# First product of the first feed-forward by Strassen over pairs of token blocks, with streamed weights and y summed in DRAM

### What is the reference?

```python
# q, k, v: (8, 8, 576, 64); pool = 8
k_p = k.reshape(B, H, Sp, pool, D).mean(axis=3)
v_p = v.reshape(B, H, Sp, pool, D).mean(axis=3)
scores = scale * np.matmul(q, k_p.transpose(0, 1, 3, 2))
scores = scores - np.max(scores, axis=-1, keepdims=True)
attn = np.exp(scores)
attn = attn / (np.sum(attn, axis=-1, keepdims=True) + 1e-09)
x = np.matmul(attn, v_p)                  # regrouped to (4608, 512)
h = x @ w_in                              # w_in (512, 2048)
y = np.maximum(0.01 * h, h) @ w_out       # w_out (2048, 512)
a, b = y @ w1, y @ w2                     # w1, w2 (512, 1024)
out = (a * b @ w3) @ w_out2               # w3 (1024, 1024), w_out2 (1024, 512)
```

### Which lines change?

The main loop goes by six pairs of token blocks (three of 2 x 288 tokens, three of 2 x 480) and by groups of two 128-wide steps. The first product of a group is seven products of 6 matmuls each (`block1`), after which ScalarE and VectorE combine the four quarters in SBUF and apply the leaky maximum. The second product follows for every two groups, a "quarter" of the 16 steps (`output`): eight outputs of 12 matmuls, each copied to SBUF and stored by GpSimd's queue to y in DRAM, the first quarter's as it is, the other three with an add in the DMA. GpSimd prepares the weight sums of `w_in` and the split of `w_out`, and stores them in DRAM; both are loaded again for every pair of blocks. Four attention pairs come ahead of the main loop and 28 within it, by `HEADS`. From the tenth attention pair on, GpSimd does the pooling of keys and values, by three adds each, in place of VectorE's reductions.

The core of the diff:

```diff
-    EARLY = PAIRS + 1
-    S1 = TILES * STEPS
+    EARLY = PAIRS
+    SIZES = [288] * 3 + [480] * 3
+    HEADS = [5, 6, 6, 8, 3, 0]
+    START = [2 * sum(SIZES[:pair]) for pair in range(len(SIZES) + 1)]
+    GROUPS1 = STEPS // 2 * len(SIZES)
+    QUARTERS = GROUPS1 // 2
+    RING1 = 4
+    FIRST_Y = 2
+    POOLED = EARLY + HEADS[0]
...
+    wi_dram = nc.dram_tensor("w_in_sums_scratch", (STEPS // 2, 2, P, 1792), F32).ap()
+    wo_dram = nc.dram_tensor("w_out1_split_scratch", (STEPS // 4, KT, P, 4, 2, P), F32).ap()
...
+        fr = sb("fr", [P, 35584], F32R)
+        moving = fr[:, 0:14336].rearrange("p (i r j n) -> p i r j n", i=7, r=2, j=2)
+        ring = fr[:, 14336:23296].rearrange("p (c r i m) -> p c r i m", c=RING, r=2, i=7)
+        staged = fr[:, 21504:23296].rearrange("p (r n) -> p r n", r=2)
+        wo = fr[:, 23296:27392].rearrange("p (m f r n) -> p m f r n", m=KT, f=4, r=2)
+        wf = fr[:, 23296:27392].rearrange("p (f r n) -> p f r n", f=4, r=2)
+        gs = fr[:, 27392:35584].rearrange("p (f t r n) -> p f t r n", f=4, t=2, r=2)
...
+        def bank1(role, n):
+            return {"x": (3, 2)[n % 2], "y": 4, "z": 5}[role]
...
+        MOMENTS = ((0.0, "qk"), (0.05, "values"), (0.12, "scores"), (0.2, "shift"), (0.3, "load"), (0.34, "exp"),
+                   (0.42, "normalize"), (0.5, "turn0"), (0.6, "keys"), (0.66, "turn1"), (0.88, "pv"), (0.97, "store"))
+        def first_plan():
+            plan, n = [], EARLY
+            for pair in range(len(SIZES)):
+                units = []
+                for q in range(4):
+                    s = 4 * pair + q
+                    a, b = 2 * s, 2 * s + 1
+                    if q == 0:
+                        units += [("block", a, 0)]
+                    units += [("block", a, i) for i in range(1, 6)] + [("block", b, 0), ("block", a, 6)]
+                    units += [("block", b, i) for i in range(1, 6)] + [("out", s, 0, 0), ("block", b, 6), ("out", s, 1, 0)]
+                    if q < 3:
+                        units += [("block", a + 2, 0)]
+                    units += [("out", s, 0, 1), ("out", s, 1, 1)] + [("out", s, k, 2) for k in range(2, 8)]
+                marks = []
+                for k in range(HEADS[pair]):
+                    marks += [(108 * (k + at) / HEADS[pair], (what, n)) for at, what in MOMENTS]
+                    if pair + 1 < len(SIZES) and n + 1 == heads_stored(pair + 1):
+                        marks += [(108 * (k + 1) / HEADS[pair], ("load_x", pair + 1))]
+                    n += 1
+                if pair + 1 < len(SIZES) and not any(mark[1][0] == "load_x" for mark in marks):
+                    marks += [(4, ("load_x", pair + 1))]
+                if pair + 1 == len(SIZES):
+                    marks += [(4, ("load_y",)), (40, ("sum_y",))]
+                marks.sort(key=lambda mark: mark[0])
+                at = 0
+                for unit in units:
+                    while marks and marks[0][0] <= at:
+                        plan += [marks.pop(0)[1]]
+                    plan += [unit]
+                    at += 2 if unit[0] == "out" and unit[3] == 2 else 1
+                plan += [mark[1] for mark in marks]
+            return plan
...
+        def prep_plan():
+            plan = []
+            for q in range(4):
+                plan += [x for n in range(4 * q, 4 * q + 4) for x in (("sums", n), ("split", n))]
+                plan += [("wo", f) for f in range(4 * q, 4 * q + 4)]
+            plan += [x for n in range(2 * STEPS, 2 * STEPS + 2 * STEPS2) for x in (("sums", n - STEPS), ("split", n - STEPS))]
+            return plan + [("wf", f) for f in range(STEPS2)]
+        PREPARED = 24
...
+            def pool_keys(n):
+                pool.wait_ge(qkv_in, 4 * DMA * (n + 1))
+                pool.wait_ge(qk_turned, n)
+                add_rows(raw_k, k_sum[:, :].rearrange("p (h d) -> p h d", h=2), key_sums, n, keys_pooled)
+            def pool_values(n):
+                pool.wait_ge(qkv_in, 4 * DMA * (n + 1))
+                pool.wait_ge(pv_done, n)
+                add_rows(raw_v, v_sum[:, :, :], value_sums, n, values_pooled)
+            def store_part(s, k):
+                pair, m, t, index = s // 4, k % 4, 1 - k // 4, 8 * s + k
+                at = START[pair] + t * SIZES[pair]
+                pool.wait_ge(part_copied, index + 1)
+                to, part = y_dram[m * P:(m + 1) * P, at:at + SIZES[pair]], y_out[:, index % 3, 0:SIZES[pair]]
+                if s % 4:
+                    pool.dma_start(to, part, accum_op=ALU.add).then_inc(part_stored[index % 3], DMA)
+                else:
+                    pool.dma_start(to, part).then_inc(part_stored[index % 3], DMA)
...
+            plan = prep_plan()
+            for what, n in plan[:PREPARED]:
+                prepare(what, n)
+            at = PREPARED
+            for what, *where in first_plan():
+                if what == "out" and where[2]:
+                    store_part(where[0], where[1])
+                often = what == "block" and where[1] in (1, 3) and at < 4 * 12
+                if (what == "out" and where[2] and where[1] % 2 or often) and at < len(plan):
+                    prepare(*plan[at])
+                    at += 1
+                if what == "values" and where[0] >= POOLED:
+                    pool_values(where[0])
+                if what == "keys" and POOLED <= where[0] + 1 < ALL_PAIRS:
+                    pool_keys(where[0] + 1)
+                if what == "sum_y":
+                    sum_y(0)
...
+            def load_wi(n):
+                sp.dma_start(ring[:, n % RING1].bitcast(F32).rearrange("p r i m -> p (r i m)"), wi_dram[n // 2 % (STEPS // 2), n % 2]
+                             ).then_inc(ring_in[n % RING1], DMA)
+            def load_wo(s, m):
+                sp.dma_start(wo[:, m].bitcast(F32).rearrange("p f r n -> p (f r n)"),
+                             wo_dram[s % 4, m].rearrange("p f r n -> p (f r n)")).then_inc(wo_in[m], DMA)
...
+                if what == "block" and where[1] == 6:
+                    n = where[0]
+                    sp.wait_ge(made1_done, made1(n, 6))
+                    for m in (2 * n + RING1, 2 * n + RING1 + 1):
+                        if m < 2 * GROUPS1:
+                            if m < STEPS:
+                                sp.wait_ge(wi_stored, DMA * (m + 1))
+                            load_wi(m)
...
+            def block1(n, i):
+                pair, size = n // 8, SIZES[n // 8]
+                s_, m_, role = MADE[i]
+                if n == 0 and i == 0:
+                    pe.wait_ge(fold_copied, F2 // P)
+                if i == 0:
+                    for j in range(2):
+                        pe.wait_ge(ring_in[(2 * n + j) % RING1], DMA * ((2 * n + j) // RING1 + 1))
+                if n % 8 == 0:
+                    pe.wait_ge(x_low, 7 * pair + i + 1)
+                if i == 0 and n >= 2:
+                    pe.wait_ge(g_ready, 4 * (n - 1))
+                if i == 1 and n:
+                    pe.wait_ge(c11_added, n)
+                if i == 2 and n:
+                    pe.wait_ge(c12_added, n)
+                if i in (3, 4, 5):
+                    pe.wait_ge(made1_copied, 3 * n + i - 2)
+                if i == 6:
+                    pe.wait_ge(c22_added, n + 1)
+                dst = ps[:, bank1(role, n), 0:size]
+                for j in range(2):
+                    sh, sl = (ring[:, (2 * n + j) % RING1, r, s_, :] for r in range(2))
+                    mh, ml = (moving[:, m_, r, j, 0:size] for r in range(2))
+                    for e, (st, mv) in enumerate(((sh, mh), (sh, ml), (sl, mh))):
+                        done = pe.matmul(dst, st, mv, start=i < 3 and j == 0 and e == 0,
+                                         stop=j == 1 and e == 2, skip_group_check=True)
+                done.then_inc(made1_done, 1)
+            def output(s, k, part):
+                size, m, t, index = SIZES[s // 4], k % 4, 1 - k // 4, 8 * s + k
+                if part != 1:
+                    pe.wait_ge(wo_in[m], DMA * (s + 1))
+                    if index >= 2:
+                        pe.wait_ge(part_copied, index - 1)
+                for f in ((0, 1), (2, 3), range(4))[part]:
+                    pe.wait_ge(g_low, 4 * (2 * s + f // 2) + (3 if t else 4))
+                    wh, wl = (wo[:, m, f, r, :] for r in range(2))
+                    gh, gl = (gs[:, f, t, r, 0:size] for r in range(2))
+                    for e, (st, mv) in enumerate(((wh, gh), (wh, gl), (wl, gh))):
+                        done = pe.matmul(ps[:, k % 2, 0:size], st, mv, start=f == 0 and e == 0, stop=f == 3 and e == 2,
+                                         skip_group_check=True)
+                if part:
+                    done.then_inc(part_done, 1)
...
+            def copy_block1(n, i):
+                size = SIZES[n // 8]
+                act.wait_ge(made1_done, made1(n, (0, 2, 3)[i]))
+                if n:
```

(241 more changed lines are left out.)

480 lines of the change are left out of this document (210 added, 270 removed).

### What does the profiler show before the change?

One profiled execution on the slowest core, in us unless ns is written; L12 is line 12 of the kernel. 1 busy time (PEld: TensorE's weight loads), 2 busy tenths in 40 slices (PEclk: granted clock), 3 DMA queues, 4 the chain that ended last, 5 costly groups with the idle time before them and its releaser, 6 DMA issues.

```text
span 1551.9 us, 20652 instructions
## 1 busy us (share of the span) xinstructions
PE 1504.4 (97%) x7564; PEld 1239.2 (80%) x7564; DVE 928.6 (60%) x1351; ACT 444.9 (29%) x780; POOL 271.0 (17%) x282
## 2 busy tenths in 40 slices
PE   6979999999999999999999999999999999999999
PEld 4757777868787778787878888878898889888987
DVE  6768788787887877878863233442542534525423
ACT  3322232232322322223223232322222322323221
POOL 3868978420000000000000002002002001020000
PEclk9989999999999999999999999999999999999999
DMA  7854665542221312222211010464555475546532
GB/s 224 247 153 142 199 221 172 181 130 54 65 80 49 96 38 80 68 51 92 55 43 55 1 46 37 151 223 174 186 234 209 153 281 197 210 177 264 214 124 107
DMA packets 102060, 212.65 MB, mean 137 GB/s; under 512 B 44656, under 2 KB 48752, under 8 KB 102000
## 3 DMA queue, kind: packets, MB, share of 16 engines
q1 hardware_dynamic: 93552, 178.28, 33.8%
q0 software_dynamic: 8448, 33.56, 6.5%
HBM read 162.53 MB, written 49.28 MB: 136 GB/s over the span
## 4 chain that ended last, share of the span: by engine, by line
PE 85%; DVE 9%; issue 2%; ACT 2%; DMA 1%; SPq 0%; DVEq 0%; ACTq 0%
PE ps L578 45%; PE ps L726 23%; PE ps L747 13%; DVE att L1076 2%; PE ps L603 2%; PE ps L631 1%; ACT fr L825 1%; DVE fr L1103 1%; PE ps L590 1%; DVE g L1095 1%; DVE att L1039 1%; DVE att L1048 1%; DVE fr L1090 1%; DMA io<-x_scratch 1%; DVE att L1036 0%
## 5 line engine op out<-in xcount | busy, mean ns | idle before, releaser
L578 PE MATMUL ps<-fr 128*128 128x512 f32 x3648 | 862.5, 393 | 16.6 <-DVE fr L1090 7.9
L578 PEld LDWEIGHTS ps<-fr 128*128 128x128 f32 x3648 | 676.8, 188 | 174.5 <-issue 16.1
L726 PE MATMUL ps<-fr 128*128 128x448 f32 (+1 forms) x1680 | 352.9, 370 | 2.0 <-issue 2.0
L726 PEld LDWEIGHTS ps<-fr 128*128 128x128 f32 x1680 | 315.2, 188 | 37.2 <-issue 3.2
L747 PE MATMUL ps<-fr 128*128 128x512 f32 x864 | 199.4, 389 | 0.0
L373 POOL TENSOR_TENSOR att<-fr 128x896 f32<-128x896 f32 (+1 forms) x5 | 10.9, 2173 | 1018.5 <-DMA fr<-y_scratch 1018.5
L747 PEld LDWEIGHTS ps<-fr 128*128 128x128 f32 x864 | 162.2, 188 | 33.1
L1090 DVE TENSOR_TENSOR fr<-g,fr 128x512 fp32r<-128x512 f32 x144 | 110.2, 766 | 101.1 <-ACT fr L825 101.1
L1095 DVE TENSOR_TENSOR g<-g,ps 128x512 f32<-128x512 f32 x144 | 98.4, 683 | 117.6 <-ACT g L825 116.4
L825 ACT ACTIVATE att<-ps 128x448 f32<-128x448 f32 (+4 forms) x226 | 100.5, 460 | 218.7 <-PE ps L726 133.2
L825 ACT ACTIVATE fr<-g 128x512 fp32r<-128x512 f32 x144 | 91.0, 632 | 251.5 <-DVE g L1095 249.4
(11 more groups left out here) (68 smaller groups left out, 871.5 us busy)
## 6 DMA issues: line engine op xcount, KB each, us to landing
fr<-w_w_sums_scratch SPq DMA_DIRECT2D x80, 896.0 KB, 5.7
fr<-w_w_out_split_scratch SPq DMA_DIRECT2D x40, 512.0 KB, 8.2
w_w_sums_scratch<-fr POOLq DMA_DIRECT2D x16, 896.0 KB, 4.6
att<-in_k SPq DMA_DIRECT2D x32, 288.0 KB
att<-in_v SPq DMA_DIRECT2D x32, 288.0 KB
att<-in_q SPq DMA_DIRECT2D x64, 144.0 KB
x_scratch<-att SPq DMA_DIRECT2D x32, 288.0 KB, 2.1
io<-x_scratch SPq DMA_DIRECT2D x9, 1024.0 KB, 5.4
```

Source lines behind the costliest of these rows:

```text
L578: last = pe.matmul(dst, s_, m_, start=start and j == 0 and e == 0, stop=stop and j == len(terms) - 1 and e == 2)
L726: done = pe.matmul(dst, st, mv, start=i < 3 and j == 0 and e == 0, stop=j == 1 and e == 2, skip_group_check=True)
```

### How long did it take before?

| what | value |
|---|---|
| time, median of 3 runs | 1554.44 us (1551.18 to 1556.06) |
| time of the profiled execution | 1553.55 us |
| its span | 1551.9 us |
| busy in the span: PE / VectorE / ScalarE / GpSimd | 97% / 60% / 29% / 17% |
| mean granted TensorE clock | 0.997 |
| chain that ended last: share of PE / VectorE | 85% / 9% |
| DMA: bytes, mean rate | 212.65 MB, 137 GB/s |

### What was predicted before the run?

The prediction took TensorE as the bound where the change acts: 1554 us less 48 (33 from matmuls, 15 from the start) gave about 1506, and 22 us of TensorE waits made it 1528 us, between 1492 and 1582.

### Faster or slower?

Run time went up by 22.4%.

The kernel takes 1900.03 us (median of 4, 1899.36 to 1911.95) against 1554.93 us: a ratio of 1.224 (95% interval 1.219 to 1.2295), 345 us slower. Where TensorE was to lose some 33 us of matmuls, it has gained idle time and a lower clock. The page of the kernel after: busy time, the granted clock by fortieths of the span, and the chain that ended last.

A forecast was written before the change was run, and what follows sets the result against it.

The forecast's parts named there:

- The matmuls: In the main loop, 3456 matmuls of about 784 us become 2160 each at 134 and 214 ns, 751 us: 33 us less.
- the charge of 22 us of TensorE waits: In the three 288 blocks, with VectorE, DMA and GpSimd heavily loaded, TensorE waits 22 us, some 6% of 345 us; none later.
- The price of 0.45 us for one of VectorE's operations: In a 288 block, 11 VectorE operations for each of 8 groups, 0.45 us each by scaling the 683 ns add: 40 us.
- The start: Ahead of the loop, with 28 us of idle TensorE in 133 us, four attention pairs instead of five take 15 us off, net.
- The strongest way to a slower kernel: In the 288 blocks DMA saturates and streaming overruns by a quarter of 345 us, some 85 us; the time ends near 1590 us.

### Why was the prediction wrong?

**Main cause.** The new work was put into engine programs that run in order, and TensorE waits for what stands behind it. Two such places make most of the 345 us. First, GpSimd: 64 items of weight preparation within the loop share its program with the stores of y and the pooling. With these items left out the kernel takes 1734 in place of 1900 us, 166 us less, and ScalarE's waits for stores of y fall from 256 to 87 us. Of the items, 40 prepare the second feed-forward, work that GpSimd did in the loop before as well; new is that stores which free buffers stand behind it. The items also move 41 MB, which was not separated; halving the streamed weights, 66 MB, gave only 44 us. Second, attention within the loop, VectorE's part of it above all: with attention's 28 pairs in the loop left out as well the kernel takes 1495 us, another 239 us less. Of these about 81 us are attention's own share of TensorE (an estimate: before, 862 us of loop less 3456 matmuls at 227 ns leave 78 us for 27 pairs, 2.9 us each), so some 158 us are waits, or matmuls at a lower clock after waits. Leaving out only seven of nine transposes on VectorE, with everything else of attention in place, took off 60 of them; how the other 100 us divide between the rest of VectorE's attention, attention's loads and the clock was not taken apart. Some 20 us remain even then: 1495 us against about 1476 for the kernel before without its 78 us of attention (an estimate).

**The matmuls: sized about right, but the gain did not come.** I forecast 134 ns for a matmul of 288 columns and 214 ns for one of 480, and 33 us of gain. With attention and the loop's preparation left out, blocks of 720 matmuls kept TensorE busy for 100.5 and 156.3 us, about 139 and 217 ns each, but took 111 and 157 us, 154 and 218 ns each with the waits. Three blocks of each at that rate make 804 us, 20 more than the 784 us of matmuls before. So the Strassen form came near its forecast only in the blocks of 480; in those of 288 TensorE still waits some 10 us a block.

**The step that failed** is the charge of 22 us of TensorE waits on the three 288 blocks, "some 6% of 345 us, and none later". These blocks took 655 us in place of 345 plus 22, and the fourth block, for which no wait was charged, 250 us, where its matmuls at the forecast's 214 ns and eight pairs of attention at 2.9 us come to some 177. In these four TensorE stood still for 268 us in all. The step was taken from busy shares: VectorE at 110 of 115 us, DMA near full, "GpSimd is as loaded". But in the second block VectorE was busy for only 122.5 of 192 us and GpSimd for 111, while TensorE stood still for 49 us. (The price of 0.45 us for one of VectorE's operations was right where it reads PSUM, 0.45 us, though scaling the 683 ns add by its columns alone gives 0.38.) A share tells how much an engine has to do, and not when the one result comes that another engine needs. Before, 24 matmuls of 227 ns, 5.4 us, stood in TensorE's program between a first product and the second product that needs its result; now a product is 6 matmuls of 288 columns, 0.81 us, and one such product stands between the one that the addition to c22 takes up and the matmuls that wait for that addition. Attention's normalization and six transposes, 6 us on VectorE, did little harm before, with TensorE busy 98.7 of 100 us. With the loop's preparation left out, TensorE waited 4.4 us for one such stretch, and 6.3 us at the longest for that addition.

**The start: right and given back.** I took 15 us off the phase ahead of the loop. TensorE's loop did start at 95 in place of 133 us, more than that. But GpSimd's first store of y went out at 171 us, behind its preparation; ScalarE, whose three buffers for y were full, waited for it, and TensorE stood still for 36.5 us. Even with attention and the loop's preparation left out, the first block took 146 us where the next took 111.

**The strongest way to a slower kernel: a wrong cause.** I named saturated DMA at 1590 us. With half of the streamed bytes gone the kernel took 1856 in place of 1900 us, so that half cost about 44 us. With all streams and adding stores in place, but attention and the loop's preparation left out, DMA carried 262 GB/s at a share of 0.88 and a block took 111 us.

**The clock made the waits dearer.** The granted clock was 0.74 in the first block and 0.82 in the second, a mean over stretches at 2.4 and at 1.2 GHz, against 1.00 in the last, where TensorE was busy 155.5 of 158 us. In the first block TensorE did nothing from 139 to 175.8 us; the 24 score matmuls right behind that took 2.20 us at 0.50 (1.2 GHz), and the same 24 took 1.24 us at 208 us, at 1.00 (2.4 GHz). The stretches (start and end, length, TensorE's busy time and matmuls, granted clock, DMA share, GB/s):

```profile
155.00:170.00 15.00, 0.00 (x0) 0.50 0.32 114
175.80:177.90 2.10, 2.10 (x24) 0.50 0.20 74
208.30:209.50 1.20, 1.20 (x26) 1.00 0.69 133
```

TensorE was busy 143 us in the second block; with attention and the loop's preparation left out it was 100.5 us at a clock of 0.98. Six pairs of attention explain some 17 us of the difference (at 2.9 us each, the estimate above); the other 25 us fit matmuls at the lower clock, but were not taken apart. The Trainium skill, "TensorE: Matmul & The Clock Gate", Part 1, says that the clock is throttled by default and that activity releases it. The trace agrees: the clock is lowest in the block with the longest waits, 0.74.

### What carries over to other kernels?

Before moving work to an idle engine, write down what stands ahead of each hand-off in that engine's program, and compare its length with the time that the waiting engine has in hand: shorter matmuls need shorter operations between their hand-offs, even where shares look low. Keep stores that free buffers off a program that also prepares data, or prepare everything ahead. When a change adds work to several in-order programs at once, expect a delay to pass from one to the next.

### What did the hardware show that I had not expected?

The store with an add costs GpSimd 0.86 us to issue (median) against 0.56 us for the plain one, and lands after 5.3 us against 3.8 us. The Trainium skill, "DMA: Bandwidth & Descriptors", SWDGE vs HWDGE vs iDMA, says that accumulating in a DMA is open to GpSimd's queue only; no run here tried another, and the stores that I put on ScalarE's queue were plain ones.

GpSimd is slow at the pooling: the first addition of a pooling of 72 x 512 took 1.37 us on average, and a whole pooling some 2.7 us in three steps, against 1.96 us for VectorE's one reduction. Yet giving it back to VectorE, together with stores from ScalarE, made the kernel 32 us slower (1766 against 1734 us, both with the loop's preparation left out). That fits the 31 us by which TensorE's waits for the addition to c22 on VectorE grew (47.3 to 78.4 us), but two things changed at once there.

GpSimd's arithmetic also slows VectorE. VectorE's subtraction of 128 x 288 that splits a result, with both inputs in SBUF, took 642 ns on average in the second and third block of the kernel after and 615 ns with the loop's preparation left out, while GpSimd still pooled; with GpSimd idle it took 454 ns, and 458 ns where GpSimd only issued the adding stores (attention and the loop's preparation left out). The addition of the same size to c22, which reads PSUM, took some 450 ns in all four. The rows of the kernel after, then of the one with GpSimd idle:

```profile
L1366 DVE TENSOR_TENSOR fr<-tmp,fr 128x288 fp32r<-128x288 f32 x64 | 40.5, 642 | 35.1 <-ACT fr L1015 33.2
L1349 DVE TENSOR_TENSOR tmp<-tmp,ps 128x288 f32<-128x288 f32 x16 | 7.2, 448 | 3.8 <-PE ps L882 3.6
```

```profile
L1367 DVE TENSOR_TENSOR fr<-tmp,fr 128x288 fp32r<-128x288 f32 x64 | 28.4, 454 | 16.1 <-ACT fr L1012 13.5
L1350 DVE TENSOR_TENSOR tmp<-tmp,ps 128x288 f32<-128x288 f32 x16 | 7.2, 449 | 2.6 <-PE ps L879 2.4
```

So part of the 166 us may be time that VectorE got back. How much was not measured, and why it happens no run here shows.
